# Attention scores: two 64-row products stacked into one 128-row pass, the halves laid by GpSimd copies

### What does this kernel compute?

```python
def _attn_ref(q, k, v, n_global, n_local):
    B, H, S, D = q.shape                       # 2, 8, 768, 64
    scores = 1.0 / np.sqrt(D) * np.matmul(q, k.transpose(0, 1, 3, 2))
    ...                                        # keep 8 global keys and 96 local ones, bias by distance
    scores = np.where(keep, scores, -1000000000.0)
    scores = scores - np.max(scores, axis=-1, keepdims=True)
    a = np.exp(scores)
    a = a / (np.sum(a, axis=-1, keepdims=True) + 1e-09)
    return np.matmul(a, v).astype(np.float32)
```

### What does the change do?

From the third block on (36 of the 48 units) two more tiles, `kd` and `qd`, and the free halves of `kh` and `ql` hold stacked operands. For the first head `qd` holds its high queries over its low queries, against `kh` with the first head's high keys in both halves; for the second head `ql` and `kd` do the same. One matmul of 128 rows for each head gives qh kh + ql kh, and one of 64 rows adds qh kl. Six matmuls become four. GpSimd copies the halves into place, part by part, with a wait on its own semaphore before each copy; TensorE waits for these copies at the start of each part instead of for VectorE's low parts. `kd` gets windows and global keys too.

```diff
--- before.py
+++ after.py
@@ -150,12 +150,14 @@
 
 
 
-        kh, kl, qh, ql = [], [], [], []
+        kh, kl, qh, ql, kd, qd = [], [], [], [], [], []
         for b in range(2):
             kh.append(take_r(f"kh{b}", NI, 2 * P))
             kl.append(take_r(f"kl{b}", NI, 2 * P))
             qh.append(take_r(f"qh{b}", NI, P))
             ql.append(take_r(f"ql{b}", NI, P))
+            kd.append(take_r(f"kd{b}", NI, 2 * P))
+            qd.append(take_r(f"qd{b}", NI, P))
         qn = [take(NI, 2 * D) for _ in range(2)]
         nbias = take(H, BW)
         nmax = take(6)
@@ -628,6 +630,12 @@
         def part_of(n, c):
             return slice(tiles(n, c)[0], tiles(n, c)[-1] + 1)
 
+        STACKED = 2
+
+        def laid(n, k):
+
+            return 10 + 18 * (n - STACKED) + k
+
         def filled(u):
 
             n, i = u // NI, u % NI
@@ -877,12 +885,34 @@
 
             def windows(n, t0, t1):
 
-                for t in (kh[n % 2], kl[n % 2]):
+                for t in (kh[n % 2], kl[n % 2]) + ((kd[n % 2],) if n >= STACKED else ()):
                     pool.tensor_copy(t[:, t0:t1, GK:P], t[:, t0 - 1:t1 - 1, P + GK:2 * P].bitcast(F32)).then_inc(kw_done, 1)
 
             def globals_(n):
-                for t in (kh[n % 2], kl[n % 2]):
+                for t in (kh[n % 2], kl[n % 2]) + ((kd[n % 2],) if n >= STACKED else ()):
                     pool.tensor_copy(t[:, 1:NI, 0:GK], t[:, 0:1, P:P + GK].broadcast_to([P, NI - 1, GK]).bitcast(F32)).then_inc(kw_done, 1)
+
+            def stack_keys(n, c):
+
+                here, first, second = (part_of(n, c), slice(P, 2 * P)), slice(0, D), slice(D, P)
+                pool.wait_ge(k_lo, 2 * n + c + 1)
+                pool.wait_ge(kw_done, laid(n, 3 * c))
+                pool.tensor_copy(kd[n % 2][(second,) + here], kh[n % 2][(second,) + here].bitcast(F32)).then_inc(kw_done, 1)
+                pool.wait_ge(kw_done, laid(n, 3 * c + 1))
+                pool.tensor_copy(kd[n % 2][(first,) + here], kh[n % 2][(second,) + here].bitcast(F32)).then_inc(kw_done, 1)
+                pool.wait_ge(kw_done, laid(n, 3 * c + 2))
+                pool.tensor_copy(kh[n % 2][(second,) + here], kh[n % 2][(first,) + here].bitcast(F32)).then_inc(kw_done, 1)
+
+            def stack_queries(n, c):
+
+                t, first, second = part_of(n, c), slice(0, D), slice(D, P)
+                pool.wait_ge(q_lo, 2 * n + c + 1)
+                pool.wait_ge(kw_done, laid(n, 12 + 3 * c))
+                pool.tensor_copy(qd[n % 2][first, t, :], qh[n % 2][first, t, :].bitcast(F32)).then_inc(kw_done, 1)
+                pool.wait_ge(kw_done, laid(n, 13 + 3 * c))
+                pool.tensor_copy(qd[n % 2][second, t, :], ql[n % 2][first, t, :].bitcast(F32)).then_inc(kw_done, 1)
+                pool.wait_ge(kw_done, laid(n, 14 + 3 * c))
+                pool.tensor_copy(ql[n % 2][first, t, :], qh[n % 2][second, t, :].bitcast(F32)).then_inc(kw_done, 1)
 
             with pool.If(f > 0):
                 for b in range(2):
@@ -894,10 +924,18 @@
                 globals_(0)
                 pool.wait_ge(k_lo, 2)
                 windows(0, cut + 1, NI)
-                for n in range(1, NB):
+                for n in range(1, STACKED):
                     pool.wait_ge(k_lo, 2 * n + 2)
                     windows(n, 1, NI)
                     globals_(n)
+                for n in range(STACKED, NB):
+                    stack_keys(n, 0)
+                    stack_keys(n, 1)
+                    pool.wait_ge(kw_done, laid(n, 6))
+                    windows(n, 1, NI)
+                    globals_(n)
+                    stack_queries(n, 0)
+                    stack_queries(n, 1)
             with pool.Else():
                 pool.nop()
 
@@ -2187,19 +2225,29 @@
                 b, c0 = n % 2, 1 if i == 0 else 0
                 for c in range(2):
                     if i == tiles(n, c)[0]:
-                        pe.wait_ge(k_lo, 2 * n + c + 1)
-                        pe.wait_ge(q_lo, 2 * n + c + 1)
+                        if n >= STACKED:
+                            pe.wait_ge(kw_done, laid(n, 15 + 3 * c))
+                        else:
+                            pe.wait_ge(k_lo, 2 * n + c + 1)
+                            pe.wait_ge(q_lo, 2 * n + c + 1)
                 if u == 1:
                     pe.wait_ge(kw_done, 4)
                 elif u == tiles(0, 1)[0] + 1:
                     pe.wait_ge(kw_done, 6)
-                elif i == 1:
+                elif i == 1 and n < STACKED:
                     pe.wait_ge(kw_done, 4 * n + 6)
                 wait(pe, sm_done, 2 * u)
-                for x, (qt, kt) in enumerate(((qh, kh), (ql, kh), (qh, kl))):
+                if n < STACKED:
+                    for x, (qt, kt) in enumerate(((qh, kh), (ql, kh), (qh, kl))):
+                        for h in range(2):
+                            r = slice(D * h, D * h + D)
+                            mm = pe.matmul(ps[:, h, c0 * P:2 * P], qt[b][r, i, :], kt[b][r, i, c0 * P:2 * P], start=(x == 0), stop=(x == 2))
+                else:
+                    for h, (qt, kt) in enumerate(((qd, kh), (ql, kd))):
+                        pe.matmul(ps[:, h, c0 * P:2 * P], qt[b][:, i, :], kt[b][:, i, c0 * P:2 * P], start=True, stop=False)
                     for h in range(2):
                         r = slice(D * h, D * h + D)
-                        mm = pe.matmul(ps[:, h, c0 * P:2 * P], qt[b][r, i, :], kt[b][r, i, c0 * P:2 * P], start=(x == 0), stop=(x == 2))
+                        mm = pe.matmul(ps[:, h, c0 * P:2 * P], qh[b][r, i, :], kl[b][r, i, c0 * P:2 * P], start=False, stop=True)
                 mm.then_inc(s_done, 1)
 
             def probs_T(u):
```

### Where does the old version spend its time?

The page is one execution under the profiler, slowest core; times in us unless marked ns, Lnnn a source line. Parts: engine busy times, 40 slices in busy tenths (PEclk is TensorE's granted clock), DMA queues, the critical chain, the costliest instruction groups (busy, mean ns, idle before and its releaser), DMA issues.

```text
span 737.5 us, 13296 instructions
## 1 busy us (share of the span) xinstructions
PE 721.7 (98%) x4938; PEld 671.6 (91%) x4938; DVE 598.4 (81%) x1154; ACT 384.5 (52%) x634; POOL 260.6 (35%) x220
## 2 busy tenths in 40 slices
PE   8999999999999999999999999999999999999995
PEld 5999998678888989899999999999999999999995
DVE  6776776899989976697987988889789799798854
ACT  4666665589888634353463452553445246254240
POOL 4101000216336500142533444274163353345446
PEclk9999999999999999999999999999999999999999
DMA  9879961599996210100110030030021012001022
GB/s 161 166 181 279 247 188 44 186 388 376 366 342 102 73 58 1 58 0 2 58 58 2 2 115 1 1 115 1 1 76 39 1 45 72 1 1 58 1 86 86
DMA packets 89685, 74.41 MB, mean 101 GB/s; under 512 B 52754, under 2 KB 66068, under 8 KB 89620
## 3 DMA queue, kind: packets, MB, share of 16 engines
q1 hardware_dynamic: 85620, 64.97, 29.3%
q0 software_dynamic: 3456, 8.43, 4.3%
q10 hardware_dynamic: 544, 0.13, 0.1%
HBM read 67.19 MB, written 6.33 MB: 100 GB/s over the span
## 4 chain that ended last, share of the span: by engine, by line
PE 84%; DVE 6%; issue 3%; POOL 3%; ACT 2%; DVEq 0%; POOLq 0%; ACTq 0%
PE ps L2575 23%; PE ps L2622 22%; PE ps L2403 12%; PE ps L2543 4%; PE ps L2509 4%; PE ps L2202 3%; PE ps L2211 3%; PE ps L2227 3%; POOL slot_lo L982 3%; PE ps L2226 2%; PE ps L2176 2%; PE ps L2245 1%; PE ps L2376 1%; ACT slot_hi L1344 1%; PE ps L2235 1%
## 5 line engine op out<-in xcount | busy, mean ns | idle before, releaser
L2575 PE MATMUL ps<-xs,w1s 128*128 128x384 f32 x1176 | 206.2, 334 | 0.0
L2575 PEld LDWEIGHTS ps<-xs,w1s 128*128 128x128 f32 x1176 | 203.5, 188 | 0.1
L982 POOL TENSOR_TENSOR slot_lo<-shared,slot_hi 128x768 fp32r<-128x768 f32 x56 | 104.0, 1858 | 196.2 <-DVE shared L2073 103.9
L2034 DVE SCALAR_TENSOR_TENSOR X<-ps,prn,X 128x256 f32<-128x256 f32 x294 | 128.2, 477 | 20.6 <-PE ps L2622 20.5
L2622 PE MATMUL ps<-w2h,slot_lo 128*128 128x256 f32 x588 | 120.6, 287 | 3.0 <-POOL slot_lo L982 2.7
L2622 PE MATMUL ps<-w2h,slot_hi 128*128 128x256 f32 x588 | 118.0, 282 | 0.0
L2622 PEld LDWEIGHTS ps<-w2h,slot_lo 128*128 128x128 f32 x588 | 91.1, 191 | 6.2 <-POOL slot_lo L982 5.8
L2622 PEld LDWEIGHTS ps<-w2h,slot_hi 128*128 128x128 f32 x588 | 91.9, 191 | 0.0
L1304 ACT ACTIVATE shared<-ps 128x384 f32<-128x384 f32 x28 | 13.8, 492 | 91.8 <-PE ps L2575 91.6
L1403 DVE TENSOR_TENSOR piece_lo<-ring,piece_hi 128x1024 fp32r<-128x1024 f32 x48 | 56.3, 1220 | 3.0 <-ACT piece_hi L1026 3.0
L1474 DVE CUSTOM_DVE_ANT_0 area<-ps,shared 128x256 f32<-128x256 f32 (+1 forms) x96 | 34.7, 399 | 24.3 <-PE ps L2202 22.4
(11 more groups left out here) (252 smaller groups left out, 1443.7 us busy)
## 6 DMA issues: line engine op xcount, KB each, us to landing
ring<-in_moe_w SPq DMA_DIRECT2D x24, 1024.0 KB, 14.3
raw<-in_moe_w SPq DMA_DIRECT2D x9, 1024.0 KB, 5.2
shared<-in_moe_w SPq DMA_DIRECT2D x8, 1024.0 KB, 15.6
raw<-in_moe_w SPq DMA_DIRECT2D x14, 512.0 KB, 3.6
X<-in_v SPq DMA_DIRECT2D x16, 192.0 KB, 3.2
ys_d<-X SPq DMA_DIRECT2D x8, 384.0 KB, 3.2
X<-in_k SPq DMA_DIRECT2D x14, 192.0 KB, 4.0
shared<-in_q SPq DMA_DIRECT2D x14, 192.0 KB, 4.2
```

What stands on the lines that cost most here:

```text
L982: pool.tensor_tensor(slot_lo[j][:, :, :], from_, slot_hi[j][:, :, :].bitcast(F32), ALU.subtract).then_inc(pool_lo, 1)
L2034: dve.scalar_tensor_tensor(X[:, t, d0:d0 + 256], ps[:, bank, c0:c0 + 256], p_, X[:, t, d0:d0 + 256], ALU.mult, ALU.add).then_inc(acc_done, 1)
L2575: mm = pe.matmul(out_, w1s[:, wp, WI[name], c, f * P:(f + 1) * P], xs[:, 3 * b:3 * b + 3, xp, XI[name], c, :], start=(not onto and x == 0 ...
```

### How long did it take before?

| | |
|---|---|
| time, median of 3 runs | 740.7 us (740.06 to 740.83) |
| profiled execution | 739.26 us, span 737.5 us |
| busy, of the span | PE 98%, PEld 91%, DVE 81%, ACT 52%, POOL 35% |
| chain that ended last | PE 84%, DVE 6%, issue 3%, POOL 3%, ACT 2% |
| scores (L2202) | 288 matmuls, six in a unit, 3% of the chain |

### What did the forecast say?

TensorE was taken to bound the kernel where the change acts; 0.10 us gained per unit, about half given back, nets some 0.05 in 36 units, 1.8 us, making 738.9 us, range 736.0 to 742.0.

### Did it help?

About level: a run takes 0.4% more time than it did.

The changed kernel takes 742.82 us (742.20 to 744.28), the kernel before beside it 740.38 us: a ratio of 1.004, 95% interval 1.003 to 1.005. It is 2.4 us slower, outside the forecast range.

What follows compares the result with a forecast made beforehand.

Steps and rivals of the forecast that it cites:

- small terms: In each of the 36 units: 0.10 us gained by two full passes, about half given back, net some 0.05 us.
- 0.24 us for the two full passes in place of 0.34: Score matmuls of a 256-column unit: two 128-row passes replace the first two 64-row pairs and give 0.10 us.
- half of that 0.10 given back by the last pair: Last 64-row pair of a unit: now first behind full rows, where first pairs show 0.22 us against 0.12.
- The 0.12 for a full pass: Full 128-row pass of 256 columns: 0.12 us each, read from two passes taking 0.24 in a later stage.
- where 0.21 stood: Last 64-row pair of a unit before the change: 0.21 us from its start to the start of the transposes.
- 0.05 gained in each: Net gain forecast on TensorE for each of the 36 units: some 0.05 us, 1.8 us in all.
- The prediction's rival: Inside each unit, switching from 128 to 64 rows costs 0.1 us extra: 36 times 0.05 lost, 742.5 us; chance of slower 0.21.
- GpSimd's copies are off the path: Eighteen GpSimd copies with waits take about 10 us in place of 1.8, without delaying the scores.
- near 63: End of the last query half's three GpSimd copies, about 0.45 us each; next block's scores start at 65.64.
- what shortens a unit on TensorE reaches the end one for one: From 20 to 118 us TensorE is busy throughout, so time saved in a unit shortens the kernel equally.

### Why was the prediction wrong?

It said 738.9 us with a range of 736.0 to 742.0; measured were 742.82, against 740.38 for the kernel before (ratio 1.004, 1.003 to 1.005).

**The main cause.** The 2.4 us have two parts. The new order of the matmuls costs TensorE time instead of giving it: with the attention's units laid side by side, the 36 units cost 0.86 us more. The other part, about as large or larger, isn't the work at all: 72 matmuls, as many weight loads and 6 waits fewer make TensorE's code 150 instructions shorter, which moves the branch at the end of the attention within the 16 KB pieces in which code is loaded. It then takes 3.76 us in place of 0.33, and the routing of the tokens (the short stage behind the attention) starts 1.2 us late. Both are shown by runs. With only the matmuls of the 36 units in the new order, on operands left as they lie, the units cost the same 0.86 us. The kernel before with nothing but its code shifted to that place was slower by a ratio of 1.0045 (1.0029 to 1.0061), with a branch of 3.67 us; and the changed kernel with its code shifted back had a branch of 0.32 us and was slower by only 1.0018 (1.0009 to 1.0028).

**The step that failed.** The prediction read rightly that two 64-row matmuls on the two halves run side by side, so that a pair costs one pass. "TensorE: Matmul & The Clock Gate" of the Trainium skill (Part 3, Packing small matmuls) says the same of tiles in different row groups; the trace agrees, with 0.12 us for the second pair of 256 columns and 0.12 for a full pass of as many. So three passes became three passes, and the whole forecast hung on small terms: 0.24 us for the two full passes in place of 0.34, and half of that 0.10 given back by the last pair. The 0.12 for a full pass was read where full passes follow one another, in a later stage. Measured are 0.41 for the two passes: 0.20 for the first, and 0.21 for the second. With the third product, too, in 128-row matmuls, so that no 64-row matmul follows, the first still takes 0.20 and the second 0.12. And measured are 0.31 for the last pair, where 0.21 stood: all of the 0.10 is given back, not half. A term that the sum didn't have helps: the scores start 0.20 us behind the work before them and not 0.32, because the switch to 64 rows has moved from there into the unit. The net, between the two timelines, is some 0.06 us lost in three of the six units of a block, nothing in two and 0.05 gained in one: 0.86 lost in 36 units, in place of 0.05 gained in each.

**What the switch costs** was shown by doing without it: with the third product, too, as two matmuls of 128 rows, the stretch of a unit, from its first score matmul to the transposes, was 0.56 us, with one full pass more than the changed kernel, which takes 0.72; and the kernel took 737.45 us beside 740.01 (one execution of each). The passes after the first took 0.12 us each there. "TensorEngine Tiling (Array Packing)" of the Trainium skill (Key Properties) states that changing the tiling mode drains the engine; the trace agrees, with about 0.1 us more wherever 128 rows and 64 rows meet (the pass in front of the pair 0.21 for 0.12, and the pair itself 0.31, as the first pair behind full rows). In the unit that makes 0.28 us. The kernel before pays about as much, 0.31: its scores start 0.32 us behind the work before them for 0.20, and its first and last pair take 0.22 and 0.21 for 0.12. So the change moved the switches and added none; what it added is that the first full pass takes 0.20 and not 0.12, and no run shows why. The prediction's rival, a switch that costs 0.1 us more than the first pair does now, put the time at 742.5. That its time was near is luck: the order of the matmuls brought only 0.86 us of the loss, and the rest came from the place of the code.

**What held.** GpSimd's copies are off the path: with all of them made and the six matmuls of before, the kernel took 740.92 us, a ratio of 0.9998 (0.9989 to 1.0007). In the changed kernel its last copy ends at 63.83 us, and the scores that need it start at 66.13; "near 63" had been forecast.

**What was missing** is any term for the code. The prediction took it that what shortens a unit on TensorE reaches the end one for one.

**A reading that fell.** In the profile of the changed kernel the granted clock stands at 0.50 (1.2 GHz) while eight filler matmuls run behind the attention, and they take 3.5 us for 1.9. That looked like the cause of the late routing. With three more fillers ahead of them these eight ran at 1.00, and the routing still began 3.1 us after them, where it was 2.1 in the kernel before: the branch sets its start. The clock does cost something when it falls a few us later, among the routing's own matmuls: with the code shifted back in the changed kernel, it was 9.85 us from the routing's first matmul to the experts, where the kernel before takes 8.86. In the profiles, one execution of each kernel, it fell between the attention and the experts in all five kernels with full passes in the attention and in none of the three with pairs alone; the reason wasn't tried.

**Still open:** how the 2.4 us of the medians divide exactly. The trace gives 0.86 for the attention and 1.2 for the branch; the shifted code alone cost the kernel before 3.4 us, of which the branch was 0.96; in its profile two late weight loads made up more. The profiled execution of the changed kernel has one of them (1.2 us near its end), and whether all executions have it wasn't seen.

### What carries over to other kernels?

Matmuls of 64 rows on the two halves already run side by side (0.12 us for a pair of 256 columns, as for one full pass), so stacking them saves a pass only where a half stands idle. What to look for in the trace is the price of switching between 64 and 128 rows: a unit that keeps to one kind of rows can beat one with fewer passes. When a small change of the work ends in a loss that no row of the changed stretch shows, look at the next branch of the engine whose instruction count has changed, and undo the count alone.

### What did the runs show of the hardware?

- The branch over skipped code behind the attention takes 0.32 to 0.33 us or 2.8 to 3.8 us on TensorE, by its place in the code alone: in the kernel with all of GpSimd's copies but the matmuls of before, whose branch stands only 6 instructions earlier than before, it took 2.80 us, of which 0.1 us was seen in the routing's start. In all six profiles with a long branch it ends 1.35 to 1.38 us after the end of a 16 KB load of TensorE's code that overlaps it; in the two with a short one the last such load had ended 2.4 and 2.7 us before the branch began. That the branch waits for this piece is inferred from these times; the trace doesn't say which code a load holds.
- Late loads of weights went together with loads of code. Over the eight profiles GpSimd could use the first half of a weight load of the last layer 1.25 to 1.77 us after its issue in 40 of 48 cases, and 2.1 to 3.5 us after it in 8. In those 8, and in no other, a 16 KB piece of TensorE's code began to load between 1.34 us before the issue and 0.04 us after it. That is a coincidence of times in every case seen; it wasn't forced in a run of its own.
- On GpSimd, a copy of 64 partitions by 512 columns takes 0.61 us, whether it stays in its half or moves to the other, about what 128 partitions by 480 columns take (0.58).
